# Two-layer feed-forward kernel on one core: a half's first two pairs in another order, and a 64-row copy made by a DMA

## The edit

Five things are changed.

1. In a half's first pair PE makes the `bank_a` products of both blocks first, and behind them the `bank_b` products of both. The wait for `halves_b_done` goes with them. In the other seven pairs the order stays.
2. DVE makes the last sum of b (`mid_sum`, `out_sum`) in the second pair behind the `act_lo` of both blocks, no longer ahead of them.
3. ACT's `copy_b_lo` stands behind the second `act_hi`, no longer between the two (in a ReLU half both places are one).
4. `mid_b` has 64 partitions; its second sum is gone, and `hi_mid` and `lo_mid` write the lower half of `mov_b` alone.
5. A new DMA, `double_mov`, copies the lower half of `mov_b` (64 partitions, high and low part, 256 KB) to the upper, and PE waits for it ahead of a second MLP's first pair. It stands on SP behind `swap_mov`.

```diff
+            def double_mov(half, to):
+                sp.wait_ge(mov_lo_done, 2 * half + 2)
+                sp.dma_start(mov_b[to][HIGH, :, :].bitcast(F32), mov_b[to][LOW, :, :].bitcast(F32))\
+                  .then_inc(mov_doubled, 16)
...
                 swap_mov(2 * b + 2, 0)
+                double_mov(2 * b + 2, 0)
                 sp.wait_ge(out_stored, 32 * b)
...
                     pe.wait_ge(mov_swapped, 32 * (half + 1))
+                    if m == 1:
+                        pe.wait_ge(mov_doubled, 16 * (b + h))
...
+                pe.wait_ge(hi_ready, before + 1)
+                hi_products(0, (HI_A, LO_A), bank_a)
+                if not first:
+                    hi_products(0, (HI_LO_B,), bank_b)
+                pe.wait_ge(hi_ready, before + 2)
+                hi_products(1, (HI_A, LO_A), bank_a)
+                if used:
+                    pe.wait_ge(halves_b_done, half)
+                if first:
+                    hi_products(0, (HI_LO_B,), bank_b)
+                hi_products(1, (HI_LO_B,), bank_b)
...
-                            if q == 1 and t == 0:
+                            if q == 1 and t == 1:
                                 copy_b_lo(half - 1)
...
-            def add_b_lo(half, targets):
+            def add_b_lo(half, target):
                 dve.wait_ge(sum_b_lo_done, half + 1)
-                for target in targets:
-                    last = dve.tensor_tensor(target, sum_b[LOW, :], sum_b_lo[:, :], ALU.add)
-                last.then_inc(b_done, 1)
+                dve.tensor_tensor(target[:, :], sum_b[LOW, :], sum_b_lo[:, :], ALU.add).then_inc(b_done, 1)
...
                             for t in range(2):
                                 elu(b, h, q, t)
-                            sums(b, kind, h, q)
+                            bank_sums(b, kind, h, q)
                             for t in range(2):
                                 lo_part(b, h, q, t)
+                        b_sums(b, kind, h, q)
```

More of the change, by code:

```diff
@@ L85, in bass_conv_mlp_mlp_kernel @@
         sum_b_lo = sb("sum_b_lo", [R, N])
-        mid_b = sb("mid_b", [P, N])
+        mid_b = sb("mid_b", [R, N])
         out_b = sb("out_b", [R, N])
@@ L108, in bass_conv_mlp_mlp_kernel @@
         mov_swapped = sem("mov_swapped")
+        mov_doubled = sem("mov_doubled")
         h_ready = sem("h_ready")
@@ L202, in _ @@
             swap_mov(2, 0)
+            double_mov(2, 0)
             load_next_x(3, 3)
@@ L217, in _ @@
             swap_mov(2 * LAST + 1, 1)
+            double_mov(2 * LAST + 1, 1)
             for half, tile in ((2 * LAST, LAST - 1), (2 * LAST + 1, LAST)):
@@ L273, in down_project, with hi_products @@
                     pe.wait_ge(w1_down_done[q // CP], 2)
-                for t in range(2):
+                def hi_products(t, columns, banks):
                     f, s = q + PAIRS * t, 2 * (q % 2) + t
[L276 to L284, removed]
+                    for n, cols in enumerate(columns):
+                        for rows, bank in zip(ROWS, banks):
+                            pe.matmul(bank[:, :], down[kind[h]][rows, f, cols], act_hi[s][rows, :],
+                                      start=first and t == 0 and n == 0, stop=False)
+                pe.wait_ge(hi_ready, before + 1)
[9 more added lines that the diff above has]
+                hi_products(1, (HI_LO_B,), bank_b)
                 for t in range(2):
@@ L441, in tap, with lo_moving @@
                                              op0=ALU.mult, op1=ALU.add).then_inc(tap_done, 1)
-            def lo_moving(to, n, full):
+            def lo_moving(to, n, full, rows=slice(0, P)):
                 mov = (mov_a, mov_b)[n][to]
-                dve.tensor_tensor(mov[:, 1, :], full, mov[:, 0, :].bitcast(F32), ALU.subtract)\
+                dve.tensor_tensor(mov[rows, 1, :], full, mov[rows, 0, :].bitcast(F32), ALU.subtract)\
                    .then_inc(mov_lo_done, 1)
@@ L453, in hi_mid @@
                 dve.wait_ge((a_done, b_done)[n], half + 1)
-                dve.tensor_copy((mov_a, mov_b)[n][to][:, 0, :], (sum_a[parity], mid_b)[n][:, :]).then_inc(mid_hi_done, 1)
+                dve.tensor_copy((mov_a, mov_b)[n][to][(slice(0, P), LOW)[n], 0, :], (sum_a[parity], mid_b)[n][:, :])\
+                   .then_inc(mid_hi_done, 1)
             def lo_mid(tile, parity, to, n):
                 dve.wait_ge(mid_hi_done, 2 * tile + n + 1)
-                lo_moving(to, n, (sum_a[parity], mid_b)[n][:, :])
+                lo_moving(to, n, (sum_a[parity], mid_b)[n][:, :], (slice(0, P), LOW)[n])
             def add_a(half, parity):
@@ L466, in add_b @@
                 dve.tensor_tensor(sum_b[:, :], bank_b[0][:, :], part_b[:, :], ALU.add).then_inc(halves_b_done, 1)
-            def add_b_lo(half, targets):
+            def add_b_lo(half, target):
                 dve.wait_ge(sum_b_lo_done, half + 1)
-                for target in targets:
-                    last = dve.tensor_tensor(target, sum_b[LOW, :], sum_b_lo[:, :], ALU.add)
-                last.then_inc(b_done, 1)
+                dve.tensor_tensor(target[:, :], sum_b[LOW, :], sum_b_lo[:, :], ALU.add).then_inc(b_done, 1)
             def mid_sum(half):
-                add_b_lo(half, (mid_b[LOW, :], mid_b[HIGH, :]))
+                add_b_lo(half, mid_b)
             def out_sum(half):
-                add_b_lo(half, (out_b[:, :],))
+                add_b_lo(half, out_b)
             def lo_part(b, h, q, t):
@@ L499, in split_mid, with bank_sums, b_sums @@
                             lo_mid(tile, parity, to, n)
-            def sums(b, kind, h, q):
+            def bank_sums(b, kind, h, q):
+                if q == 0 and not (kind == FIRST and h == 0):
+                    if kind == END and h == 1:
+                        dve.wait_ge(out_stored, 32 * (b - 1))
+                    add_a(2 * b + h - 1, 1 - h)
+                    add_b(2 * b + h - 1)
+            def b_sums(b, kind, h, q):
                 if kind == FIRST and h == 0:
@@ L505, in sums @@
                 half = 2 * b + h - 1
[L506 to L510, removed]
                 if q == 1 and (h == 0 or kind == FIRST):
```

## The computation

```python
x = attn_out.reshape(B * S, D)        # a softmax-weighted causal window of 7 taps over x, D = 192
h = np.maximum(x @ w_in, 0.0)         # first MLP, d_ff = 2048
x = h * h @ w_out
h = x @ w_in2                         # second MLP, d_ff = 2048
g = np.where(h > 0.0, h, np.exp(np.minimum(h, 0.0)) - 1.0)
return g @ w_out2                     # 16384 rows of 192
```

## Baseline

| | |
|---|---|
| median of 3 runs | 2282.43 us (2282.22 to 2282.66) |
| the profiled execution | 2282.71 us, of which its span 2280.9 us |
| PE busy | 2236.6 us (98%), 19456 products |
| weight loads busy | 1817.9 us (80%) |
| DVE busy | 1775.9 us (78%) |
| ACT busy | 1546.2 us (68%) |
| share of PE in the chain that ended last | 82%; DVE 9%, ACT 3% |
| DMA | 70.83 MB, mean 31 GB/s |

### One profiled run, no edit

The page is one execution under the profiler, slowest core; times in us unless marked ns, Lnnn a source line. Parts: engine busy times, 40 slices in busy tenths (PEclk is TensorE's granted clock), DMA queues, the critical chain, the costliest instruction groups (busy, mean ns, idle before and its releaser), DMA issues.

```text
span 2280.9 us, 50934 instructions
## 1 busy us (share of the span) xinstructions
PE 2236.6 (98%) x19456; PEld 1817.9 (80%) x19456; DVE 1775.9 (78%) x2935; ACT 1546.2 (68%) x2826; POOL 47.0 (2%) x36
## 2 busy tenths in 40 slices
PE   5999999999999999999999999999999999999998
PEld 4788888888888888888888888888888888888887
DVE  7787777787777877777877778777778777787777
ACT  4676677766677666777666776667766667666675
POOL 5300000000000000000000000000000000000000
PEclk9999999999999999999999999999999999999999
DMA  4210110100110001101001110011010110100100
GB/s 113 65 28 25 28 35 26 35 25 23 30 35 26 25 26 28 35 26 35 21 28 30 28 33 25 26 28 35 26 35 16 29 34 26 35 25 26 28 17 24
DMA packets 78261, 70.83 MB, mean 31 GB/s; under 512 B 4512, under 2 KB 70048, under 8 KB 78240
## 3 DMA queue, kind: packets, MB, share of 16 engines
q1 hardware_dynamic: 78240, 70.54, 11.7%
HBM read 24.39 MB, written 12.58 MB: 16 GB/s over the span
## 4 chain that ended last, share of the span: by engine, by line
PE 82%; DVE 9%; issue 4%; ACT 3%; DMA 0%; DVEq 0%; ACTq 0%; SPq 0%
PE bank_h L261 40%; PE bank_a L280 16%; PE bank_a L291 9%; PE bank_b L291 9%; PE bank_b L284 8%; DVE act_lo L483 3%; DVE act L491 2%; DVE expo L489 2%; DVE mid_b L471 1%; ACT sum_b_lo L340 1%; ACT expo L368 1%; ACT part_b L334 1%; DVE conv_b L440 1%; DVE conv_a L440 0%; DMA x_cols<-in_x_dram 0%
## 5 line engine op out<-in xcount | busy, mean ns | idle before, releaser
L483 DVE TENSOR_TENSOR act_lo<-act,act_hi 128x512 fp32r<-128x512 f32 x1024 | 685.4, 695 | 290.0 <-ACT act L362 269.7
L280 PE MATMUL bank_a<-act_hi,down 64*128 64x512 f32 x4096 | 631.6, 386 | 0.4 <-ACT act_hi L373 0.3
L373 ACT CAST act_hi<-act 128x512 fp32r<-128x512 f32 x512 | 319.0, 623 | 345.3 <-DVE act L491 343.3
L280 PEld LDWEIGHTS bank_a<-act_hi,down 64*128 64x128 f32 x4096 | 383.8, 184 | 80.5 <-ACT act_hi L373 1.2
L352 ACT ACTIVATE relu<-bank_h 128x512 f32<-128x512 f32 x512 | 278.6, 596 | 226.8 <-PE bank_h L261 226.8
L291 PE MATMUL bank_a<-act_lo,down 64*128 64x512 f32 x2048 | 407.1, 394 | 11.0 <-DVE act_lo L483 10.7
L284 PE MATMUL bank_b<-act_hi,down 64*128 64x512 f32 x2048 | 402.5, 390 | 1.4
L291 PE MATMUL bank_b<-act_lo,down 64*128 64x512 f32 x2048 | 399.6, 387 | 0.0
L491 DVE TENSOR_TENSOR act<-bank_h,expo 128x512 f32<-128x512 f32 x512 | 354.2, 692 | 17.5
L368 ACT ACTIVATE expo<-bank_h 128x512 f32<-128x512 f32 x512 | 278.0, 595 | 126.4 <-PE bank_h L261 126.3
L261 PE MATMUL bank_h<-mov_a,up_hi 64*128 64x512 f32 x2048 | 317.5, 388 | 25.4 <-DMA mov_s<-mov_a 23.9
(11 more groups left out here) (45 smaller groups left out, 1713.1 us busy)
## 6 DMA issues: line engine op xcount, KB each, us to landing
mov_s<-mov_a SPq DMA_DIRECT2D x128, 256.0 KB, 3.4
x_cols<-in_x_dram SPq DMA_DIRECT2D x32, 536.0 KB, 4.3
out_dram<-sum_a SPq DMA_DIRECT2D x32, 256.0 KB, 2.7
out_dram<-out_b SPq DMA_DIRECT2D x32, 128.0 KB, 2.4
raw_down<-in_moe_w_out_dram SPq DMA_DIRECT2D x16, 192.0 KB, 3.4
raw_up<-in_moe_w_in_dram SPq DMA_DIRECT2D x16, 128.0 KB, 3.2
raw_up<-in_moe_w_in_dram SPq DMA_DIRECT2D x16, 64.0 KB, 3.1
x_cols<-in_x_dram SPq DMA_DIRECT2D x1, 512.0 KB, 4.4
```

The costliest lines, as they stand in the source:

```text
L280: pe.matmul(bank[:, :], w[rows, f, cols], hi[rows, :], start=begin, stop=False)
L373: act.copy(act_hi[s][:, :], act32[s][:, :]).then_inc(hi_ready, 1)
L483: dve.tensor_tensor(act_lo[s][:, :], act32[s][:, :], act_hi[s][:, :].bitcast(F32), ALU.subtract)\
```

## Forecast, written ahead of the run

PE, busy 98% of the span, bounds the kernel through its waits. 31 ELU halves x (0.18 + 0.58 + 0.04) = 24.8, half 63 0.18, half 1 0.76: 25.7 us off 2282.7 gives 2257.0, range 2250.5 to 2263.5.

## Measured

Change in run time: -1.1%.

The changed kernel took 2257.97 us (median of 4 runs, 2257.09 to 2258.62), the kernel before beside it 2282.32 (2281.8 to 2282.66). The ratio is 0.9892, with a 95% interval of 0.9880 to 0.9904: faster by 24.4 us. Forecast were 2257.0 and 25.7 us.

What follows compares the result with a forecast made beforehand.

Steps and rivals of the forecast that it cites:

- First pair: ELU half's first pair: wait for `sum_b` turns into one for `act_lo`; step 4.67 to 4.49, gain 0.18 us.
- Second pair: ELU half's second pair: both waits for low parts go; step 4.91 to 4.33, gain 0.58 us.
- Third pair: ELU half's third pair: Exp 0.5 later, `act_hi` just in time, put at nothing; step 4.35 to 4.31, gain 0.04 us.
- rival (c): Third pair's `act_hi` late by 0.1 to 0.2 for 30 halves: 3 to 6 us back, 2260 to 2263; chance 0.12.
- Half 1: Half 1, a ReLU half: second pair's wait for `act_lo` behind two `mid_b` sums all goes, gain 0.76 us.
- The DMA: `double_mov` lands 3.4 us from issue, by 1073; PE wants it at 1082.76, 9 us to spare, no cost.
- Rival (d): PE waits for the DMA's copy ahead of each ELU half; at 15.3 us landing it gives 2298.6; chance 0.03.
- Rival (a): All of PE's waits go because the first pair's low parts cost nothing: 32 us, 2250.7; chance 0.08.
- Rival (b): First pair gives nothing, as the wait for `act_lo` costs what that for `sum_b` did: 19.9 us, 2262.8; chance 0.11.
- rival (e): PE's waits are not DVE's lateness but something the rows hide; nothing moves, 2282; chance 0.04.
- The restart of the stream: 0.02 us left in the second pair's step for PE's stream restarting behind the first pair's stall.
- whether loads could pass a waiting load: Skill's rule that PE pulls weight loads ahead, at the `sum_b` wait: sum 0.9 us smaller; prediction followed the trace instead.

Runs made afterwards that it cites:

- P alone: Kernel before with only PE's new order in a half's first pair and the wait for `halves_b_done` moved; 2282.15 us, ratio 0.9997.
- D alone: Kernel before with only the `double_mov` DMA and one sum of b in place of two, still ahead of the low parts; 2261.44 us, ratio 0.9907.
- lo_first: Changed kernel, with DVE making the first low part ahead of `sum_b` in an ELU half's first pair; 2252.16 us, ratio 0.9867.
- P and M: Changed kernel without the DMA: PE's new order, last sum of b and ACT's copy moved, both sums DVE's; 2264.59 us, ratio 0.9922.
- M alone: Kernel before with only the last sum of b behind the low parts and ACT's copy behind the second cast, both sums DVE's; 2265.12 us, ratio 0.9922.

## Afterwards

### Why the prediction was right

**First pair: right.** The wait for `sum_b` is gone and turned into one of 0.16 and 0.30 for the low parts; the mean step is 4.473 for a forecast of 4.49. That ACT and DVE would keep their times, and that the step ends some 0.59 behind the last load, both hold (0.56 and, in the run with P alone, 0.57).

**Second pair: right in size, one cause too many.** 4.325 for 4.33. The prediction named the sum that is gone and the one that is moved in one breath. The runs show that either alone does it (4.308 and 4.305), so one of them was superfluous; half 63, cited for it, in fact already showed the case of D alone.

**Third pair: right, with nothing to spare.** Forecast was an even reckoning, `act_hi` at the time at which PE's load wants it, with 0.2 as the bound of a miss. It came out even: DVE starts the third pair 2.47 behind the second maximum's end (reckoned 2.44, before 2.90), `act_hi` is 0.06 late, and the step is 4.321 where 4.31 was forecast. So 0.01 of it is rival (c)'s mechanism, some 0.5 us over all halves. That it cost no more was in part luck: the reckoning had no margin, and the runs without the DMA show that 0.28 more on DVE costs 0.24 a half.

**Half 1: right in the second pair, missed by accident in the first.** 5.08 fell to 4.32 (forecast 0.76, measured 0.76). The first pair's 1.3 us more in this one profile is nearly the whole gap between the forecast 25.7 and the 24.4 measured between the profiled executions (2282.71 and 2258.32). The rest is small: the 31 ELU halves gave 24.6 for 24.8, and the start before half 1 was 0.1 shorter. The repeated profile, without the long tap, took 2256.7, and its half 1 was 0.7 shorter than before.

**The DMA: right, though the landing time was put too low.** It takes 4.2 us to landing and not the 3.4 of the swaps in the earlier trace rows. Its row on the page, and its issue in the ReLU half behind the rows shown:

```profile
mov_b<-mov_b SPq DMA_DIRECT2D x32, 256.0 KB, 4.2
```

```profile
1058.76 0.54 SPq L182 DMA_DIRECT2D mov_b<-mov_b  x1
```

It lands at 1062.96, and PE begins the next ELU half at 1072.10, so 9.1 us are left, as forecast. No wait of PE for it appears, and the steps in which it runs stay at 4.31. Rival (d) is out. Rival (a) needed low parts that cost nothing; only the extra edit of `lo_first` came near it, at 2252.2. Rival (b) had nothing come back in the first pair. It is out by the first step, which is 4.47 in the four combinations with P and 4.65 to 4.66 in those without; even with P alone the first pair gives its 0.18, and it is the second pair that takes it back. Rival (c) holds for 0.01 of a step, and rival (e), that nothing moves, is out by the time. The restart of the stream, 0.02 a step, is in the rows as before, and again the next load comes 0.10 behind the one that waits; whether loads could pass a waiting load was not tried.

### What to carry to other kernels

Price a wait by what arrives next behind it on the engine that delivers, not by its own idle time: moving PE's wait for the sum back by four products was worth nothing until DVE's next deliveries were on time, and 4 to 5 us after. Where an engine idles for one input, look for ready work queued behind that wait; putting one low part there gave 0.17 us a half, as much as PE's reordering. When a change has several parts, run them apart: here the DMA and the new PE order reach the whole gain, and the move adds nothing to them, though alone it would have brought 0.57 us a half.

### What the runs showed of the hardware that was not expected

GpSimd's work on SBUF stretches DVE's operations: two low parts from 1.28 to 2.30 us, a 128x512 cast from 0.42 to 2.07. Moving either engine's work moved the loss to whatever DVE did next to it. The sums that read a bank kept their length: `sum_a` took 0.68 at 75.04 in the changed kernel, while GpSimd was at work from 74.53 to 75.70. And the same tap took 1.19 us in one execution of the changed kernel and 2.22 in another, in which it fell beside another operation of GpSimd; with GpSimd idle, in the run with its late start, it took 0.75. A copy of 256 KB from one half of a tile's partitions to the other landed in 4.2 us behind two of the same size that landed in 3.4.

What one late load costs a step, with its lateness taken against 0.23 behind the load ahead of it (the waits in brackets are 0.04 longer): 0.35 us for 0.43 (`sum_b` before), 0.25 for 0.34 (P and M), 0.08 for 0.18 (M alone) and 0.01 for 0.06 (changed kernel). So a small lateness is nearly free, but not quite.
